# 36 transposes of the identity on TensorE ahead of the first scores

## The chip, the cores and the metric

One core of a Trainium2 chip runs the kernel. The metric is the time of one execution on the device, in microseconds (us); the median of three runs stands for the kernel. A separate profiled execution gives the trace.

## What is computed

Pooled attention over 16 heads of 1152 keys and 64 columns, then two layers of a feed-forward network over 1152 rows. Queries are averaged in pairs, so there are 576 of them for each head.

```python
def _attn_ref(q, k, v):
    q_pool = q.reshape(B, H, S // factor, factor, D).mean(axis=3)
    scores = scale * np.matmul(q_pool, k.transpose(0, 1, 3, 2))
    scores = scores - np.max(scores, axis=-1, keepdims=True)
    attn = np.exp(scores)
    attn = attn / (np.sum(attn, axis=-1, keepdims=True) + 1e-09)
    return np.matmul(attn, v)

h = x @ w_in;  g = np.maximum(0.01 * h, h);  x = g @ w_out          # first layer, 512 -> 2048 -> 512
h = x @ w_in;  g = h * np.tanh(softplus(h));  out = g @ w_out       # second layer, same sizes
```

## The kernel before

Heads are worked on in eight pairs. A pair has nine tiles of 128 rows (queries of both heads). Matrices are kept as a high part and a low part, both of type float32r, whose sum is the float32 value; this splitting is the work of ScalarE (ACT), VectorE (DVE) and GpSimd (POOL) beside the softmax.

Every engine runs its own list of instructions in program order and meets the others at semaphores. The attention part is a loop over steps. At step s, TensorE (PE) makes the scores of tile s (six matmuls, twelve for the fifth tile of a pair, in banks 0 to 2, L720), transposes the probabilities of tile s - 3 (18 transposes of 64x64, in banks 3 to 6, L733) and does a part of the values matmul of a group of tiles (bank 7, L748). Each 64x64 transpose uses one half of the array's rows, so they run in pairs. DVE takes the row maximum of tile s (L566), and makes the low parts of the transposed tiles (L571) and the reciprocals (L577, L582). ACT takes the exponential of tile s - 1 (L425) and makes the high parts (L433). POOL normalises tile s - 2 (L353).

PE can start the scores of a tile only when DVE's maximum of the tile before has emptied the banks (L715).

The first pair is special. SP issues its loads first: k of head 0 twice (L206, L207), q of head 0 twice (L208, L209), q of head 1 twice (L210, L211), k of head 1 twice (L212, L213), then v. ACT and DVE split them (L415, L420, L546, L551, L557), and POOL does the q of head 1 (L302 to L306). DVE's L557 for head 1 stands in its list after the maximum of tile 1.

For the second pair SP loads q (L234) and k (L226) in the same buffers as soon as the first are used. POOL splits them between its normalise steps: k at steps 0 to 2 (L329, L335), then v (L342, L347), the sum of q at step 4 (L313), its high and low part at step 5 (L317, L322). SP copies the results to the scores' operands (k: L243, L244; q: L253, four copies, issued once POOL's L322 is done). The scores of tile 9, the first of the second pair, wait for these copies (L699 to L701). All later pairs go the same way.

After the attention, PE runs the two layers: up (L775) and down (L802) matmuls of 384 columns, close to without a break.

PE's list begins with two waits (L685, L686): for the identity, made by POOL at L291 and L293, and for a gap in q_st that DVE sets to zero at L539. The identity is an operand of the transposes; the transposes write through `ps`, which is all eight banks. Bank 7 belongs to the values matmul.

Of the kernel before, what the change touches and what calls it, by code (L numbers as in the profile page):

```python
# [10 lines left out]
P = 128  # L11


def attention_two_mlps(nc, q, k, v, w, out):
# [8 lines left out]


    NPAIR, _, S = k.shape
    D = P // 2
    NQ = S // 2
# [24 lines left out]
    with ExitStack() as whole:  # L52
# [3 lines left out]
        def sb(stack, name, shape, dt=F32):  # L56
            return stack.enter_context(nc.sbuf_tensor(name, shape, dt))

        ps = whole.enter_context(nc.psum_tensor("ps", [P, 8, 512], F32))
# [9 lines left out]
        ident = sb(whole, "ident", [P, P])  # L69
# [614 lines left out]
        def _(pe):  # L684
            pe.wait_ge(ident_ready, 1)  # L685
            pe.wait_ge(zeroed, 1)  # L686

            def scores(tile):

                n, t = divmod(tile, PT)  # L690
                if tile == 1:
                    pe.wait_ge(q_first_lo, 2)
                if t == 0:
                    if n == 0:
                        pe.wait_ge(k_first_lo, 1)
                        pe.wait_ge(q_first_lo, 1)
                    else:
                        for j in range(2):
                            pe.wait_ge(k_moved[j], 16 * n)  # L699
                        for j in range(4):  # L700
                            pe.wait_ge(q_moved[j], 16 * n)  # L701
                if t == 4:
                    if n == 0:
                        pe.wait_ge(k_first_lo, 2)
                        pe.wait_ge(qB_lo, 1)
                    else:
                        for j in range(2, 4):
                            pe.wait_ge(k_moved[j], 16 * n)
                parts = []
                if t <= 4:  # L710
                    parts.append((2 * n % 3, t * P))
                if t >= 4:
                    parts.append(((2 * n + 1) % 3, NQ if t == 4 else NQ + GAP + D + (t - 5) * P))
                if tile >= 1:
                    pe.wait_ge(max_done, tile)  # L715
                for bank in range(3):
                    c = bank * PIECE
                    todo = [(slot, col, part) for slot, col in parts for part in range(2)]
                    for i, (slot, col, part) in enumerate(todo):
                        last = pe.matmul(ps[:, bank, 0:PIECE], q_st[:, n % 2, part, col:col + P],  # L720
                                         k_st[:, slot, c:c + PIECE], start=(i == 0), stop=(i == len(todo) - 1))
                last.then_inc(scores_ready, 1)
# [56 lines left out]
            for step in range(STEPS):  # L779
                if step < TILES:  # L780
                    scores(step)
                if 0 <= step - 3 < TILES:
                    for fill in fills_at(step - 3):
                        transpose(fill)
                if values_at(step) is not None:
                    values(*values_at(step))
                if step >= STEPS - LAG:
                    up(step - STEPS + LAG)
# [54 lines left out]
```

## Time and profile before

| | us |
|---|---|
| median of three runs | 680.97 |
| lowest and highest run | 680.58, 681.58 |
| profiled execution | 677.4 |
| its span, first to last instruction | 675.6 |
| PE busy in it | 644.4 |
| first scores matmul | 9.49 |
| first scores of the second pair | 41.35 |

The span is the time from the first to the last instruction of the profiled execution. All times in the rows below are counted from its start. PE is the matmuls, PEld the loads of the stationary operand, which overlap them. A matmul's duration in the trace includes its way through the array, so matmuls that follow one another overlap in the rows: six that take 0.34 us each can end after 1.3 us in all.

### The profile page before, as it was taken

How to read it: one execution, taken by the hardware profiler on the slowest of the kernel's cores; microseconds unless marked ns; L12 is line 12 of the kernel's file. 1: busy time of each engine (PE TensorE's matmuls, PEld its weight loads, DVE VectorE, ACT ScalarE, POOL GpSimd, SP SyncE). 2: the span in 40 equal slices, each digit the busy share in tenths (PEclk: the TensorE clock that was granted, in tenths of full speed). 3: DMA queues.
4: the chain of work that ended last, by engine and by line, in shares of the span. 5: the costliest groups of instructions: out<-in, count | busy, mean ns of one | idle time of the engine just before them, and what ended most of it. 6: DMA issues, size and time to landing. Idle time of an engine off the chain costs nothing.

```text
span 675.6 us, 12136 instructions
## 1 busy us (share of the span) xinstructions
PE 644.4 (95%) x4656; PEld 614.8 (91%) x4656; DVE 495.9 (73%) x966; ACT 359.1 (53%) x627; POOL 278.1 (41%) x227
## 2 busy tenths in 40 slices
PE   2799999999999998999999999999899999999997
PEld 2698988988898888899999999999899999999996
DVE  3798998998898983783343346446988888888886
ACT  3687887878797785431211122334654454445443
POOL 3878878787887557990000004765300000000000
PEclk9999999999999999999999999999999999999999
DMA  8656574535645003450000001332000010001001
GB/s 244 199 159 143 140 177 115 167 91 157 135 139 133 1 1 125 162 182 32 0 1 1 1 0 64 125 125 93 1 1 1 0 48 1 2 0 48 1 1 47
DMA packets 17626, 51.77 MB, mean 77 GB/s; under 512 B 2208, under 2 KB 3744, under 8 KB 17568
## 3 DMA queue, kind: packets, MB, share of 16 engines
q1 hardware_dynamic: 17568, 51.00, 26.3%
q8 instruction: 37, 0.61, 0.4%
q14 instruction: 21, 0.17, 0.1%
HBM read 32.11 MB, written 2.36 MB: 51 GB/s over the span
## 4 chain that ended last, share of the span: by engine, by line
PE 84%; DVE 6%; DMA 4%; POOL 2%; ACT 1%; issue 1%; SPq 1%; ACTq 0%; DVEq 0%
PE ps L775 28%; PE ps L802 28%; PE ps L720 12%; PE ps L748 11%; PE ps L733 5%; DVE prob L566 3%; DMA q_st<-q_raw 2%; DMA q_raw<-in_q_dram 1%; DMA w_raw<-in_w_dram 1%; SPq L253 1%; DVE numer L634 1%; POOL w_st L367 0%; POOL q_raw L322 0%; POOL prob L353 0%; DVE pT_lo L571 0%
## 5 line engine op out<-in xcount | busy, mean ns | idle before, releaser
L802 PE MATMUL ps<-g_hi,w_st 128*128 128x384 f32 x768 | 211.3, 335 | 7.4 <-DVE x_lo L662 2.8
L775 PE MATMUL ps<-x_hi,w_st 128*128 128x384 f32 x768 | 212.8, 338 | 0.0
L802 PEld LDWEIGHTS ps<-g_hi,w_st 128*128 128x128 f32 x768 | 140.2, 188 | 9.3 <-DVE g_lo L623 3.2
L367 POOL TENSOR_TENSOR w_st<-w_raw,w_st 128x512 fp32r<-128x512 f32 x64 | 89.7, 1430 | 135.9 <-ACT w_st L455 135.9
L775 PEld LDWEIGHTS ps<-x_hi,w_st 128*128 128x128 f32 x768 | 140.5, 188 | 0.0
L775 PE MATMUL ps<-x_lo,w_st 128*128 128x384 f32 x384 | 129.9, 338 | 0.0
L802 PE MATMUL ps<-g_lo,w_st 128*128 128x384 f32 x384 | 128.6, 335 | 0.0
L720 PE MATMUL ps<-k_st,q_st 128*128 128x384 f32 x480 | 101.4, 350 | 18.5 <-DVE q_st L551 9.5
L566 DVE TENSOR_SCALAR_CACHE_REDUCE prob<-ps 128x1152 f32<-128x1152 f32 x72 | 97.6, 1356 | 23.1 <-PE ps L720 22.3
L353 POOL TENSOR_SCALAR prob<-prob,recip 128x1152 f32<-128x1152 f32 x72 | 88.8, 1233 | 53.1 <-DVE recip L582 52.7
L571 DVE TENSOR_TENSOR pT_lo<-ps,pT_hi 128x640 fp32r<-128x640 f32 (+1 forms) x144 | 106.3, 750 | 2.6 <-ACT pT_hi L433 2.0
L720 PEld LDWEIGHTS ps<-k_st,q_st 128*128 128x128 f32 x480 | 85.1, 195 | 22.9 <-issue 13.5
L433 ACT CAST pT_hi<-ps 128x640 fp32r<-128x640 f32 (+1 forms) x144 | 85.1, 644 | 33.9 <-PE ps L733 33.1
L617 DVE TENSOR_TENSOR g_raw<-ps,g_raw 128x384 f32<-128x384 f32 x48 | 26.7, 556 | 94.6 <-ACT g_raw L482 94.5
L425 ACT ACTIVATE prob<-prob,negmax 128x1152 f32<-128x1152 f32 x72 | 91.1, 1265 | 7.3 <-DVE prob L566 7.3
L482 ACT ACTIVATE g_raw<-ps 128x384 f32<-128x384 f32 x48 | 23.5, 490 | 126.2 <-PE ps L775 126.2
L748 PE MATMUL ps<-pT_hi,v_cat 128*128 128x384 f32 (+1 forms) x288 | 87.1, 322 | 1.5 <-DVE x_sum L589 1.5
L748 PE MATMUL ps<-pT_lo,v_cat 128*128 128x384 f32 (+1 forms) x288 | 83.6, 310 | 0.0
L775 PEld LDWEIGHTS ps<-x_lo,w_st 128*128 128x128 f32 x384 | 72.1, 188 | 0.0
L802 PEld LDWEIGHTS ps<-g_lo,w_st 128*128 128x128 f32 x384 | 72.1, 188 | 0.0
L733 PEld LDWEIGHTS ps<-ident,prob 64*128 64x128 f32 x1296 | 46.6, 139 | 19.1 <-issue 19.0
L748 PEld LDWEIGHTS ps<-pT_hi,v_cat 128*128 128x128 f32 x288 | 54.5, 189 | 5.2 <-issue 1.7
(54 smaller groups left out, 698.1 us busy)
## 6 DMA issues: line engine op xcount, KB each, us to landing
w_raw<-in_w_dram SPq DMA_DIRECT2D x32, 512.0 KB, 3.2
q_st<-q_raw SPq DMA_DIRECT2D x28, 288.0 KB, 4.4
v_raw<-in_v_dram SPq DMA_DIRECT2D x16, 288.0 KB, 4.8
q_raw<-in_q_dram SPq DMA_DIRECT2D x7, 576.0 KB, 4.6
k_raw<-in_k_dram SPq DMA_DIRECT2D x7, 576.0 KB, 6.3
k_st<-k_hi SPq DMA_DIRECT2D x14, 288.0 KB, 3.2
k_st<-k_raw SPq DMA_DIRECT2D x14, 288.0 KB, 3.9
out_dram<-y_out SPq DMA_DIRECT2D x12, 192.0 KB, 2.2
```

Of the source, the lines that this page charges most:

```text
L353: pool.tensor_scalar(p, p, recip[:, tile % NS:tile % NS + 1], 1.0, ALU.mult, ALU.mult)\
L367: pool.tensor_tensor(w_slot(1, u % NF, c.start, c.stop), w_raw[:, u % NR, c], w_slot(0, u % NF, c.start, c.stop).bitcast(F32), ALU.subtract)\
L425: act.activation(p, p, ACT.Exp, bias=negmax[:, s], scale=-1.0, accum_out=rowsum[:, s])\
L433: act.copy(fill_at(pT_hi, fill), fill_from(fill)).then_inc(hi_done, 1)
L566: dve.tensor_scalar(prob[:, s, :].rearrange("p (c n) -> p c n", c=3), score_banks(), -QSCALE, None, ALU.mult, ALU.min, accum_out=negmax[:, ...
L571: dve.tensor_tensor(fill_at(pT_lo, fill), fill_from(fill), fill_at(pT_hi, fill).bitcast(F32), ALU.subtract).then_inc(lo_done, 1)
L617: dve.tensor_tensor(g, up_bank(u), g, ALU.max).then_inc(leaky_done, 1)
L720: last = pe.matmul(ps[:, bank, 0:PIECE], q_st[:, n % 2, part, col:col + P], k_st[:, slot, c:c + PIECE], start=(i == 0), stop=(i == len(tod ...
L733: last = pe.transpose(fill_banks(fill)[:, h, i * D:i * D + D], prob[r, tile % NS, (first + i) * P:(first + i + 1) * P], ident[r, r])
L748: last = pe.matmul(ps[:, 7, 0:width], v_cat[:, head % 4, kt, :, :].rearrange("p a d -> p (a d)"), (pT_hi, pT_lo)[part][:, kt, col:col + wi ...
L775: last = pe.matmul(up_bank(u), w_slot(a, ft, kt * P, kt * P + P), (x_hi, x_lo)[b][:, kt, tokens(bk)], start=(kt == 0 and n == 0), stop=(kt ...
L802: last = pe.matmul(down_bank(dt), w_slot(a, ft, DM + dt * P, DM + dt * P + P), (g_hi, g_lo)[b][:, u % NG, :], start=(ft == 0 and n == 0), ...
```

## The change

Between PE's two first waits and the definition of its steps stands a loop of 36 transposes. Each takes the 128x128 identity as input and as identity, and writes its result to the first 128 columns of bank 7. No result of them is read. They signal nothing and wait for nothing beyond the two waits ahead of them.

```diff
--- before.py
+++ after.py
@@ -685,6 +685,9 @@
             pe.wait_ge(ident_ready, 1)
             pe.wait_ge(zeroed, 1)
 
+            for _ in range(36):
+                pe.transpose(ps[:, 7, 0:P], ident[:, :], ident[:, :])
+
             def scores(tile):
 
                 n, t = divmod(tile, PT)
```

## Rows read from the trace of the kernel before

**Rows 1.** The page: busy time and share by engine; the chain's shares.
```profile
PE 644.4 (95%) x4656; PEld 614.8 (91%) x4656; DVE 495.9 (73%) x966; ACT 359.1 (53%) x627; POOL 278.1 (41%) x227
...
PE 84%; DVE 6%; DMA 4%; POOL 2%; ACT 1%; issue 1%; SPq 1%; ACTq 0%; DVEq 0%
```

**Rows 2.** Windows: stretch, length, busy us of PE, PEld, DVE, ACT, POOL; clock, DMA.
```profile
16.80:20.60 3.80, 2.29 (x6) 1.78 (x6) 3.09 (x6) 1.35 (x2) 2.00 (x2) 1.00 0.73 254
20.70:24.30 3.60, 3.45 (x24) 2.82 (x24) 1.45 (x5) 1.83 (x3) 3.60 (x4) 1.00 0.62 231
28.00:31.00 3.00, 2.02 (x24) 1.63 (x24) 3.00 (x7) 2.65 (x6) 2.68 (x3) 1.00 1.00 267
40.00:50.00 10.00, 10.00 (x116) 8.98 (x112) 9.85 (x22) 8.97 (x17) 6.68 (x7) 1.00 0.43 146
```

**Rows 3.** Timeline of PE, 0 to 60 us: start, us, line, operands, [idle before].
```profile
9.49 2.26 PE L720 MATMUL ps<-k_st,q_st 128*128 128x384 f32 x6 [9.49 <-DVE q_st L551]
...
20.77 2.29 PE L720 MATMUL ps<-k_st,q_st 128*128 128x384 f32 x6 [1.46 <-DVE prob L566]
22.98 1.23 PE L733 MATMUL ps<-ident,prob 64*128 64x64 f32 x18
24.60 2.35 PE L720 MATMUL ps<-k_st,q_st 128*128 128x384 f32 x12 [0.39 <-DVE prob L566]
...
28.41 1.31 PE L720 MATMUL ps<-k_st,q_st 128*128 128x384 f32 x6 [0.75 <-DVE prob L566]
...
41.35 1.23 PE L720 MATMUL ps<-k_st,q_st 128*128 128x384 f32 x6
```

**Rows 4.** By line, durations min/median/max: L720 before and after 24 us; L733 before.
```profile
L720 PE MATMUL ps<-k_st,q_st x24: 522/522/688, 9.5 to 22.5; 128*128 128x384 f32 x24
...
L720 PE MATMUL ps<-k_st,q_st x78: 333/336/444, 24.6 to 58.1; 128*128 128x384 f32 x78
...
L733 PE MATMUL ps<-ident,prob x18: 311/311/366, 23.0 to 23.9; 64*128 64x64 f32 x18
```

**Rows 5.** Timeline of the first 25 us: the identity, and two steps of DVE.
```profile
1.18 0.29 POOL L293 TENSOR_SCALAR_AFFINE_SELECT ident<-ident 128x128 f32<-128x128 f32 x1 [0.24 <-POOL ident L291]
17.00 1.35 DVE L557 TENSOR_TENSOR k_st<-k_hi,k_st 64x1152 fp32r<-64x1152 f32 x1
19.34 1.36 DVE L566 TENSOR_SCALAR_CACHE_REDUCE prob<-ps 128x1152 f32<-128x1152 f32 x1 [0.61 <-PE ps L720]
```

**Rows 6.** Timeline of POOL, from 15 to 33 us.
```profile
15.31 1.40 POOL L347 TENSOR_TENSOR v_cat<-v_raw,v_cat 128x576 fp32r<-128x576 f32 x1
18.51 1.15 POOL L329 TENSOR_SCALAR k_hi<-k_raw 128x1152 fp32r<-128x1152 f32 x1 [1.80 <-DVE k_st L557]
21.13 1.23 POOL L353 TENSOR_SCALAR prob<-prob,recip 128x1152 f32<-128x1152 f32 x1
29.93 1.23 POOL L353 TENSOR_SCALAR prob<-prob,recip 128x1152 f32<-128x1152 f32 x1 [0.32 <-DVE recip L582]
31.89 1.42 POOL L322 TENSOR_TENSOR q_raw<-q_sum,q_raw 128x576 fp32r<-128x576 f32 x1
```

**Rows 7.** By line, DMA issues L226 and L253, then min/median/max to landing.
```profile
L226 SPq DMA_DIRECT2D k_raw<-in_k_dram x1: 432/432/432, 9.5 to 9.5; - x1
DMA to landing us min/median/max: 7.7/7.7/7.7
...
L253 SPq DMA_DIRECT2D q_st<-q_raw x4: 608/722/1400, 33.3 to 35.5; - x4
DMA to landing us min/median/max: 3.3/4.6/5.3
```

**Rows 8.** The chain that ended last, at the fourth pair: start, us, what.
```profile
93.53 6.71 DMA q_st<-q_raw
100.25 0.24 issue
```

**Rows 9.** Timeline of PE, between the two layers.
```profile
476.48 0.41 PE L802 MATMUL ps<-g_hi,w_st 128*128 128x384 f32 x1 [2.83 <-DVE x_lo L662]
```

## The prediction

> **What bounds the kernel now.** I read the page first [rows 1]. TensorE (PE) is busy for 644.4 of 675.6 us, and 84% of the chain that ended last is PE's. So a change at the start pays only if it brings forward the moment from which PE has no more gaps. The windows [rows 2] show where PE is not full: 2.29 of 3.80 us from 16.8 to 20.6 us, 10.00 of 10.00 us from 40 to 50 us; before 9.49 us there is no matmul at all [rows 3]. The timeline of PE [rows 3] shows why the first part is slow. Six scores matmuls (L720, 384 columns) last 2.26 to 2.29 us in the four bursts of tiles 0 to 3 (the first and the last stand in the rows, 9.49 and 20.77 us, so one every (20.77 - 9.49) / 3 = 3.76 us), but 1.31 us in the burst of 28.41 us. The rows by line [rows 4] say the same of single matmuls: 522 ns median before 24 us, 336 ns after. That is PE's clock, 1.2 GHz against 2.4 GHz: 384 columns are 320 ns at the one and 160 ns at the other. The clock column reads 1.00 even in the slow stretches, so the level must be read from the durations. The clock rose between the transposes of 22.98 us (311 ns) and the twelve matmuls of 24.60 us (2.35 us).
>
> **What the change adds.** 36 transposes of 128x128 on PE, between its first two waits and the first scores. Nothing is removed or moved, no semaphore is added. They write columns 0 to 127 of bank 7; its first other use is the first values matmul, behind the scores of tile 6, which starts its sum anew, so nobody waits for them and they cost no later work.
>
> **When they run.** The identity is ready at 1.18 + 0.29 = 1.47 us [rows 5] (the zeroed gap, one small memset, earlier), so PE begins at about 1.55 us. PE is empty until 9.49 us, and what opens the first scores is DVE's subtraction L551 [rows 3], which does not depend on PE. The cover is therefore 7.9 us, or 7.9 / 36 = 0.22 us for each transpose.
>
> **What one transpose costs.** The trace has none of 128x128. The nearest row is the 64x64 transpose with a weight load of the same 128 columns [rows 4]: 18 of them, in nine pairs, last 1.23 us at the low clock [rows 3], so a pair takes (1.23 - 0.31) / 8 = 0.115 us. The weight load sets that pace (128 columns at 1.2 GHz are 0.107 us), and a pass of 128 columns is as long. I take 0.11 us: 36 x 0.11 = 4.0 us, from 1.55 to 5.5 us. From above, if load and pass do not overlap, the price is 0.22 us, and they end at 9.5 us, just inside the cover. From below it is half of 0.115 us, at the high clock throughout, ending at 3.6 us. Within these bounds the added work costs the end nothing; if one took more than 0.22 us, every further 0.01 us would delay the first scores by 0.36 us.
>
> **What it can give back.** Only the clock. Suppose that it is high at 9.49 us and stays so. A tile is a burst of PE and then DVE's maximum, 3.76 us together, of which 3.76 - 2.26 = 1.50 us are not PE's; with 1.31 us for the burst it is 2.8 us. Tile 2's burst then starts at 9.49 + 2 x 2.8 = 15.1 us instead of 9.49 + 2 x 3.76 = 17.0 us: 1.9 us saved. DVE does L557 at that moment (17.00 us before, 1.35 us long [rows 5]), so it ends at 16.4 us instead of 18.35. Then come two small DVE steps, 19.34 - 0.61 - 18.35 = 0.38 us, and the maximum of tile 2 at 16.8 instead of 19.34 us, now held by DVE itself. Tile 3's burst starts at 16.8 + 1.4 = 18.2 instead of 20.77 us, and its maximum ends at 18.2 + 2.8 = 21.0 us instead of 20.77 + 3.76 = 24.5 us. Scores are now 3.5 us ahead. Next comes POOL. Its split of the next keys (L329, 18.51 us) waited for the subtraction of L557; that would now be done at 16.4 us and POOL is free at 16.71 us [rows 6]. But the keys it splits were issued at 9.5 us and took 7.7 us to land [rows 7], that is about 17.2 us, so POOL gains 18.51 - 17.4 = 1.1 us, not 2.0. From there POOL has no idle time until 29.6 us; the 0.32 us it then waited for DVE (29.93 us row) goes too, because DVE is as far ahead as PE, over 2 us: 1.4 us. PE loses some of its lead to POOL: tile 0 is normalised by 21.13 + 1.23 - 1.1 = 21.3 us [rows 6], its transposes take 0.8 us at the high clock, and tile 4's scores follow at 22.1 instead of 24.60 us [rows 3]. PE is 2.5 us ahead. The last gate is tile 9, the first of the second pair. It needs four copies of q (L253), which SP issues when POOL's L322 (31.89 us) has ended: 31.89 + 1.42 = 33.3 us before [rows 6, 7], 31.9 us now. The last is issued at 35.5 us and lands 5.3 us later, 40.8 us [rows 7], now 39.4 us. Where this gate sets the chain, PE starts 0.24 us after the landing [rows 8]: 39.65 us. Tile 9 started at 41.35 us [rows 3], so the shift that remains is 41.35 - 39.65 = **1.7 us**. PE alone would have had 2.5 us. After it PE is full [rows 2], later copies of q depend on POOL and DVE steps that wait for PE's tiles, and the shift stays to the end.
>
> The bounds on this gain: if the copies' landing does not move at all because of other traffic, only 0.3 us remain (I do not expect it: the copies are asked for by POOL's end alone); if they did not gate at all, 2.5 us. I take 1.7 us.
>
> **Against the measured times.** The profiled execution took 677.4 us with a span of 675.6; the runs have a median of 680.97 (680.58 to 681.58), 3.6 us more, which no view explains. The sum against the profiled execution is 677.4 - 1.7 = 675.7 us; I carry the difference over: 680.97 - 1.7 = **679.3 us**, or 0.25% less.
>
> **Does the clock rise, and is it still high at 9.49 us?** For the rise: bursts of 2.26 us in 3.76 us did not raise it three times in a row; the fourth, followed by transposes so that PE was busy almost without a break from 20.77 to 24.21 us (3.45 of 3.60 us [rows 2]), did. The new stretch is 4.0 us without a break. For staying: PE idled 2.83 us ahead of the matmul of 476.48 us [rows 9], and that one took 0.41 us, where the first of a burst at the low clock took 0.69 (the longest in [rows 4]). At 0.11 us each the new gap is 9.49 - 5.5 = 4.0 us, more if the clock rises on the way and the rest runs faster; no row has such a gap. At 0.22 us each there is hardly a gap.
>
> **Rivals.**
> - *The clock falls back in the gap.* It rises by 5.5 us or so and is low again at 9.49 us. Then the profile is that of before with 36 transposes in an idle stretch: 681.0 us. For it: 4.0 us is longer than any idle stretch that the trace shows as harmless. Against it: 2.83 us was harmless, and if a transpose costs more than 0.11 us the gap shrinks. The Trainium skill (TensorE: Matmul & The Clock Gate, section Why this matters for your kernels) warns that an idle gap between bursts sends the clock back to its low level, and by that rule this rival, with no gain, would be the forecast.
> - *Transposes do not raise the clock.* Also 681.0 us. Against it: what distinguished the fourth burst from the three before it was the 18 transposes behind it [rows 3]. For it: those matmuls and transposes stood together, and no row has transposes alone. The Trainium skill (TensorE: Matmul & The Clock Gate, section Part 4: PE-mode transpose) says that transpose mode does not count as activity in the way matmuls do; by the skill nothing is gained, by the row of 22.98 us the 1.7 us are.
> - *It is high at first and falls among the thin early bursts.* With only tile 0 fast, POOL still starts at 17.4 us, but DVE and PE are 1.0 us ahead instead of 2.5: about 680.0 us. Against it: the stretch from 28 to 31 us has PE busy for 2.02 of 3.00 us and stayed high [rows 2].
> - *Slower: the transposes outlast their cover.* The place is PE's queue ahead of the first scores. If each took what a 384-column matmul takes at the low clock, (2.26 - 0.52) / 5 = 0.35 us [rows 3, 4], they would end at 1.55 + 12.6 = 14.15 us, 4.7 us late. With the clock high, the path over L557, POOL and the copies gives back 2.0 + 0.32 + 0.47 (the slack of the copies at 41.35 us, 0.5) less 0.24, some 2.6 us: 2.1 us slower, 683.1 us. It decides from (7.9 + 2.6) / 36 = 0.29 us each. Against it: the 64x64 rows are at 0.115 us.
>
> **How the numbers follow.** High clock kept: 0.50; falls in the gap: 0.22; transposes don't count: 0.13; falls among the bursts: 0.05; outlast the cover: 0.07; something unforeseen, as likely up as down: 0.03. About 0.2% (1.4 us) is what a measurement can tell from no change. The 1.7 us of the first case are so near to it that I give 0.43 of its 0.50 to faster, with 0.02 of the rest, and 0.07 to same. Faster 0.45, same 0.45, slower 0.10. The range reaches from 678.2 (2.5 us gained, and a little for the spread of the runs) to 681.8 (no gain, upper end of the spread); it leaves out the slow rival and the tails.
>
> **What the profile after would show.** Transposes at L689 from 1.55 us, at 0.11 us apart or less, ended by 5.5 us (9.5 at most); first scores at 9.49 us. If the clock is high there, the first six last 1.31 us, matmuls at about 336 ns instead of 522; if not, 2.26 us, and one of the first two rivals holds; transposes that turn twice as fast midway tell that the clock rose and fell. POOL's L329 at 17.4 us and tile 9's scores at 39.65 us test the 1.7 us. I would be wrong above all if the gap is too long for the clock, or if PE's lead is lost at POOL or at the copies of q in a way other than reckoned.

## The result and the profile after

The changed kernel is faster, and by more than predicted. Five executions had a median of 677.97 us (676.47 to 679.30) against 681.43 us for the kernel before (680.58 to 681.58): ratio 0.9949 with a 95% interval of 0.9930 to 0.9968, or 3.46 us. A second measurement on another occasion, with 12 executions against 35, gave 678.06 against 680.41 us: ratio 0.9965 (0.9947 to 0.9983), or 2.4 us. The forecast was 1.7 us, in a range down to 678.2 us; the first median lies 0.2 us below that range. Of the 3.46 us, 0.46 us is the kernel before itself: its median was 680.97 us over the three executions that the prediction had, and 681.43 us over five. The medians of 681.03 us in the table below count one execution of the kernel before at a granted clock of 0.57, which took 1043.08 us; without it they are 680.62 us, and the ratios leave it out.

The profiled execution was the slowest of the first five, 679.3 us with a span of 677.5 us, while the profile of before was of a fast one (677.4 and 675.6 us). So the two profiles do not show the gain as a difference of spans; they must be read stretch by stretch. First the page after, beside [rows 1] (busy us and share of the span by engine; the granted clock in tenths, a digit for each 40th of the span; the chain's shares):

```profile
PE 652.7 (96%) x4692; PEld 622.9 (92%) x4692; DVE 488.1 (72%) x966; ACT 358.6 (53%) x627; POOL 278.6 (41%) x227
...
PEclk8799999999999999999999999999899999999999
...
PE 85%; DVE 6%; DMA 3%; POOL 2%; ACT 1%; issue 1%; SPq 1%; ACTq 0%; DVEq 0%
```

PE has 36 matmuls more. The clock row is now below 9 in three slices, because the clock now rises early and its falls are recorded; before its first rise the row of the kernel before simply shows full clock, which its durations contradict [rows 4]. The timeline of PE in the profile after, against [rows 3]:

```profile
1.52 6.37 PE L689 MATMUL ps<-ident 128*128 128x128 f32 x36 [1.52 <-POOL ident L293]
10.09 1.28 PE L723 MATMUL ps<-k_st,q_st 128*128 128x384 f32 x6 [2.19 <-DVE q_st L551]
12.92 2.24 PE L723 MATMUL ps<-k_st,q_st 128*128 128x384 f32 x6 [1.55 <-DVE prob L566]
...
20.37 2.29 PE L723 MATMUL ps<-k_st,q_st 128*128 128x384 f32 x6 [1.46 <-DVE prob L566]
22.61 1.22 PE L736 MATMUL ps<-ident,prob 64*128 64x64 f32 x18
24.21 3.44 PE L723 MATMUL ps<-k_st,q_st 128*128 128x384 f32 x12 [0.38 <-DVE prob L566]
...
42.05 1.23 PE L723 MATMUL ps<-k_st,q_st 128*128 128x384 f32 x6
```

The transposes end at 7.9 us and the first burst runs at the high clock: 1.28 us. The second takes 2.24 us, the third and the fourth 2.29 us, as at the low clock: it has fallen again. The windows say it too (the number ahead of the DMA share is the granted clock; 0.50 is the low level, 1.2 GHz):

```profile
10.00:11.30 1.30, 1.21 (x6) 0.99 (x6) 0.63 (x1) 0.34 (x1) 0.00 (x0) 1.00 1.03 234
13.00:16.00 3.00, 2.17 (x6) 1.66 (x6) 0.80 (x1) 2.20 (x3) 2.83 (x4) 0.50 1.05 415
20.00:24.00 4.00, 3.46 (x24) 2.82 (x24) 1.85 (x6) 1.90 (x3) 4.00 (x4) 0.50 0.87 303
477.30:480.40 3.10, 3.10 (x11) 3.10 (x11) 3.03 (x7) 1.94 (x5) 0.93 (x1) 0.50 0.00 0
```

The last row is a second loss: behind the idle stretch between the layers, which in the profile before was harmless [rows 9], the clock is low for some 3 us here, and PE works on only 11 matmuls in 3.10 us. The same stretch of the kernel before:

```profile
477.00:480.00 3.00, 3.00 (x19) 3.00 (x18) 2.93 (x7) 1.84 (x5) 0.90 (x1) 1.00 0.02 5
```

The first matmul behind the idle stretch takes 0.41 us in both profiles, so its duration alone, on which the prediction leaned, does not tell whether the clock holds.

This execution also started late. The first scores came at 10.09 us, because the first q landed 0.6 us later; in the chain of waits the load of q takes 6.19 us here and 5.59 us in the profile before. In all later profiles of kernels with 36 transposes or fewer the first scores were at 9.44 to 9.83 us, so nothing shows that the transposes delay the loads.

### The profile page after: what moved, and what is told of

Read it like the earlier page. It is cut to its first block, busy times and chain, and to the rows that moved or that the text cites. A ratio compares the mean times of both kernels' runs of the same rounds, so it can differ in the third digit from the quotient of the medians.

```text
span 677.5 us, 12208 instructions
## 1 busy us (share of the span) xinstructions
PE 652.7 (96%) x4692; PEld 622.9 (92%) x4692; DVE 488.1 (72%) x966; ACT 358.6 (53%) x627; POOL 278.6 (41%) x227
## 4 chain that ended last, share of the span: by engine, by line
PE 85%; DVE 6%; DMA 3%; POOL 2%; ACT 1%; issue 1%; SPq 1%; ACTq 0%; DVEq 0%
PE ps L778 28%; PE ps L805 28%; PE ps L723 12%; PE ps L751 11%; PE ps L736 5%; DVE prob L566 3%; DMA q_st<-q_raw 2%; DMA q_raw<-in_q_dram 1%; SPq L253 1%; DVE numer L634 1%; DMA w_raw<-in_w_dram 0%; POOL w_st L367 0%; POOL q_raw L322 0%; POOL prob L353 0%; DVE pT_lo L571 0%
## 5 line engine op out<-in xcount | busy, mean ns | idle before, releaser
L566 DVE TENSOR_SCALAR_CACHE_REDUCE prob<-ps 128x1152 f32<-128x1152 f32 x72 | 97.6, 1356 | 22.9 <-PE ps L723 22.1
```

Of the source, the lines that this page charges most:

```text
L566: dve.tensor_scalar(prob[:, s, :].rearrange("p (c n) -> p c n", c=3), score_banks(), -QSCALE, None, ALU.mult, ALU.min, accum_out=negmax[:, ...
```

## Experiments

Two theories stood after the result. Theory A: the gain is the clock in the first tiles, held for one or two bursts only. Theory B: executions of one kernel differ by as much as the gain, since the clock rises and falls at other moments in each, and the comparison of two profiles (or of five executions) says little. The last column is where tile 9, the first of the second pair, starts in the one profiled execution of each kernel. The ratios are worked out from all the executions and differ by up to 0.001 from the quotient of the two medians.

| kernel | median, us | before beside it, us | ratio (95% interval) | tile 9, us |
|---|---|---|---|---|
| before, profile of the front part | | | | 41.35 |
| the change, first measurement | 677.97 | 681.43 | 0.9949 (0.9930 to 0.9968) | 42.05 |
| b_same | 679.86 | 680.41 | 0.9992 (0.9972 to 1.0012) | 43.39 |
| a_again | 678.06 | 680.41 | 0.9965 (0.9947 to 0.9983) | 41.48 |
| n12 | 680.96 | 680.41 | 1.0003 (0.9985 to 1.0020) | 43.34 |
| n48 | 678.94 | 680.41 | 0.9975 (0.9956 to 0.9995) | 42.64 |
| fill | 677.03 | 681.03 | 0.9943 (0.9921 to 0.9965) | 40.61 |
| gap | 679.87 | 681.03 | 0.9984 (0.9967 to 1.0002) | 43.12 |
| late18 | 678.74 | 681.03 | 0.9964 (0.9944 to 0.9984) | 42.00 |
| both | 677.12 | 681.03 | 0.9943 (0.9920 to 0.9965) | 41.06 |
| fillonly | 676.91 | 680.22 | 0.9952 (0.9933 to 0.9970) | 41.71 |
| fillq | 676.28 | 680.22 | 0.9948 (0.9931 to 0.9965) | 39.39 |
| n72 | 680.49 | 680.22 | 1.0012 (0.9993 to 1.0030) | 43.79 |
| best | 674.63 | 680.16 | 0.9922 (0.9908 to 0.9935) | 38.99 |

### The kernel before, again (b_same)

No edit.

> The kernel before, unchanged, so that its own executions can be read one by one. Theory A (the gain of the change is the high clock during the first score tiles): the first burst of six scores matmuls takes 2.26 us, tile 9 starts near 41.4 us, ratio to the kernel before 1.000 within 0.002. Theory B (executions of any kernel differ because the clock rises and falls at other moments): its spans scatter by 3 us or more as those of the changed kernel do, 674.7 to 677.5 us, and the difference of the two medians is partly such scatter.

Its 12 executions ranged from 677.80 to 681.32 us, and the 35 of the kernel before beside them from 677.04 to 684.17 us. The profile on which the prediction rests (677.4 us) would have been the second fastest of those 35. In its own profile PE's timeline differs from [rows 3] mainly at one place, tile 4:

```profile
20.95 2.29 PE L720 MATMUL ps<-k_st,q_st 128*128 128x384 f32 x6 [1.46 <-DVE prob L566]
23.17 1.22 PE L733 MATMUL ps<-ident,prob 64*128 64x64 f32 x18
24.79 4.18 PE L720 MATMUL ps<-k_st,q_st 128*128 128x384 f32 x12 [0.40 <-DVE prob L566]
28.90 0.94 PE L733 MATMUL ps<-ident,prob 64*128 64x64 f32 x18
30.43 1.31 PE L720 MATMUL ps<-k_st,q_st 128*128 128x384 f32 x6 [0.58 <-DVE prob L566]
...
43.39 1.23 PE L720 MATMUL ps<-k_st,q_st 128*128 128x384 f32 x6
```

The twelve matmuls of tile 4 take 4.18 us, not the 2.35 us of [rows 3]: here the clock rises during the next transposes, behind tile 4 instead of ahead of it. Tile 9 starts 2.0 us later, 0.2 us of it from the first scores, which came at 9.68 us. Among the kernels below whose early bursts are slow as well, n12 has the same 4.18 us, and gap takes 4.03 us and starts tile 9 at 43.12 us. Of four profiles with slow early bursts, only the one in the front part has the early rise. Both theories hold a part: the ratio is 1 as A expects (though not tile 9 at 41.4 us), and the scatter is as large as B says. How often the kernel before has the early rise is not known: one profile shows one execution.

The front part is not the only source of the scatter. From tile 9 to the end of the span the profiles of this section and of the result take 633.2 to 636.0 us. In 11 of the 14 profiles PE idles for 2.83 to 2.85 us between the layers. Where the clock held there (before, b_same, a_again, late18, fill) this rest took 633.2 to 634.6 us; where it fell (the profile after, n12, n48, n72, fillonly, fillq) 634.2 to 636.0 us. The two kinds overlap, so the fall is a part of the scatter and not all of it.

### The change, again (a_again)

No edit against the changed kernel.

> The changed kernel again. Theory A: ratio 0.995 as before, 3.4 us faster, and the first burst takes 1.3 us in the profile. Theory B: the ratio moves towards 1.000 when both kernels run on the same chip in the same call, and the mean granted clock of an execution (0.985 to 0.995 so far) orders the spans.

The gain is there with the kernels side by side, 2.4 us, so it is no scatter. It came out smaller than the 3.4 us of Theory A, whose value the interval (1.2 to 3.6 us) still holds. The mean granted clock orders the times only loosely: 678.87 to 679.77 us at 0.985, 675.71 to 679.44 us above it. But it shows that the rise and the fall are no accident of one profile: it is 0.985 to 0.992 in all 12 executions, and never under 0.995 in the 35 of the kernel before, whose low stretch ahead of the first rise is not recorded. The timeline of the profiled one shows two fast bursts, then the fall:

```profile
1.53 7.02 PE L689 MATMUL ps<-ident 128*128 128x128 f32 x36 [1.53 <-POOL ident L293]
9.53 1.28 PE L723 MATMUL ps<-k_st,q_st 128*128 128x384 f32 x6 [0.99 <-DVE q_st L551]
12.37 1.28 PE L723 MATMUL ps<-k_st,q_st 128*128 128x384 f32 x6 [1.55 <-DVE prob L566]
15.11 2.29 PE L723 MATMUL ps<-k_st,q_st 128*128 128x384 f32 x6 [1.46 <-DVE prob L566]
...
22.75 4.21 PE L723 MATMUL ps<-k_st,q_st 128*128 128x384 f32 x12
```

Tile 4 is as slow as in b_same, yet starts 2.04 us earlier (22.75 against 24.79 us), and tile 9 is 1.91 us earlier. One fast burst brings the next forward by some 1 us, two by 2 us. Here neither POOL nor the copies of q take that away; in n72, below, the copies do hold tile 9.

### Fewer, more, later (n12, n48, late18, n72)

```diff
-            for _ in range(36):
+            for _ in range(12):
```

> 12 transposes instead of 36. At the 0.213 us that one took in the profile after they end at 1.52 + 2.6 = 4.1 us. Theory A: too short to raise the clock or to keep it, the first burst takes 2.26 us and the time is that of the kernel before, ratio 0.999 to 1.001. A rival, that the work on PE as such helps (any early activity): a part of the gain, ratio near 0.997.

```profile
1.53 2.82 PE L689 MATMUL ps<-ident 128*128 128x128 f32 x12 [1.53 <-POOL ident L293]
9.62 2.26 PE L723 MATMUL ps<-k_st,q_st 128*128 128x384 f32 x6 [5.27 <-DVE q_st L551]
```

No gain, and a slow first burst behind an idle stretch of 5.27 us. The low pace can be read here: (2.82 - 0.42) / 11 = 0.218 us a transpose. A low level is recorded only once the clock has been high, and in this profile it is recorded (0.50 from 9 to 20 us): so here the clock rose and had fallen again before the scores, as that rival of the prediction says. But this is the one execution of 12 in which it did. Its mean granted clock is 0.982; the other 11 have 0.997 to 1.000, as most executions of the kernel before, so no low stretch was recorded at their start, and the clock had not risen ahead of it. In most executions, then, 12 transposes fail because they do not raise the clock at all.

48 instead of 36:

> 48 transposes. With the pace of the profile after (0.213 us until the clock rose, 0.109 us then) they end near 9.1 us, so that the idle gap ahead of the first scores is under 1.5 us instead of 2.2 us. Theory A: clock high at the first scores in every execution, ratio as with 36 or better, 0.993 to 0.996. The rival that more transposes get in the way of the first scores: they outlast the cover where the clock rises late, first scores 0.3 to 1 us later, ratio 0.997 or more.

```profile
1.52 7.01 PE L689 MATMUL ps<-ident 128*128 128x128 f32 x48 [1.52 <-POOL ident L293]
9.86 1.28 PE L723 MATMUL ps<-k_st,q_st 128*128 128x384 f32 x6 [1.33 <-DVE q_st L551]
12.70 2.26 PE L723 MATMUL ps<-k_st,q_st 128*128 128x384 f32 x6 [1.55 <-DVE prob L566]
```

One fast burst. The ratio, 0.9975, is the one that the rival gave, but not by its mechanism: the transposes end at 8.53 us and the first scores are not late. It lies 0.001 above that of 36, and the intervals overlap widely, so no order of the two is shown. Theory A gave 0.993 to 0.996, and the interval reaches down to 0.9956.

18 transposes that begin only when the second load of k has landed:

```diff
-            for _ in range(36):
+            pe.wait_ge(k_twice[1], 16)
+            for _ in range(18):
```

> 18 transposes, begun when the second load of k has landed (5.5 us), so that they end near 9.4 us at the low clock and no idle gap is left. Theory A (two things are needed, a rise and no long gap after it): the clock is high at the first burst as with 36, ratio 0.996 to 0.998. Rival (the number matters): 18 are too few to raise it in time, first burst 2.26 us, ratio 0.999 to 1.001.

```profile
5.80 4.08 PE L690 MATMUL ps<-ident 128*128 128x128 f32 x18 [5.80 <-DMA k_raw<-in_k_dram]
9.57 1.60 PE L724 MATMUL ps<-k_st,q_st 128*128 128x384 f32 x6
12.72 1.28 PE L724 MATMUL ps<-k_st,q_st 128*128 128x384 f32 x6 [1.55 <-DVE prob L566]
15.46 1.31 PE L724 MATMUL ps<-k_st,q_st 128*128 128x384 f32 x6 [1.46 <-DVE prob L566]
...
15.30 1.43 POOL L347 TENSOR_TENSOR v_cat<-v_raw,v_cat 128x576 fp32r<-128x576 f32 x1
...
15.44 2.50 DVE L557 TENSOR_TENSOR k_st<-k_hi,k_st 64x1152 fp32r<-64x1152 f32 x1
```

Half as many transposes, placed against the first scores, give the same ratio (0.9964) as 36. The clock rises inside the first burst (1.60 us) and tiles 1 and 2 are fast; the mean clock is 0.985 to 0.992 in all 12 executions, as in a_again, so it rose early in each. Here the first scores themselves carry on the work that raises the clock. So 36 are not needed if PE goes from the transposes into the scores without a gap. The last two rows are taken up under fill.

72 transposes:

> 72 transposes ahead of the first scores instead of 36. At 0.213 us until the clock rises near 6 us and 0.109 us after they end at 11.5 to 12 us, so the first scores come 2 to 2.5 us late. By the prediction's slow rival a delay up to 2.6 us is given back if the clock stays high through the early tiles; it does not stay high, so more of it should show: ratio 0.999 to 1.002, against 0.995 to 0.997 with 36. Rival (the delay is hidden because tile 9 waits for the copies of q anyway): ratio as with 36.

```profile
1.53 10.53 PE L689 MATMUL ps<-ident 128*128 128x128 f32 x72 [1.53 <-POOL ident L293]
11.81 1.29 PE L723 MATMUL ps<-k_st,q_st 128*128 128x384 f32 x6
14.66 1.30 PE L723 MATMUL ps<-k_st,q_st 128*128 128x384 f32 x6 [1.55 <-DVE prob L566]
17.41 2.29 PE L723 MATMUL ps<-k_st,q_st 128*128 128x384 f32 x6 [1.46 <-DVE prob L566]
...
43.79 1.29 PE L723 MATMUL ps<-k_st,q_st 128*128 128x384 f32 x6 [0.93 <-DMA q_st<-q_raw]
```

They outlast the cover: first scores at 11.81 us, 2.2 us late, and the gain of the two fast bursts is used up (ratio 1.0012, no difference). That is the slow rival's mechanism. What is given back is about the delay of 2.2 us: tile 9 starts at 43.79 us against 43.39 us in b_same. There it has waited 0.93 us for the copies of q.

### Holding the clock through the early bursts (fill, fillonly)

```diff
                 if step < TILES:
                     scores(step)
+                if step < 4:
+                    for _ in range((10, 10, 14, 10)[step]):
+                        pe.transpose(ps[:, 7, 0:P], ident[:, :], ident[:, :])
```

> The changed kernel with further transposes of the identity into bank 7 behind the scores of tiles 0 to 3 (10, 10, 14 and 10). Theory A: the thin bursts let the clock fall after tile 0 or 1; with PE busy between them it stays high, all four bursts take 1.3 us, tile 9 starts at 39.5 to 40.0 us (it was 41.5 to 42.0 with the change alone), held then by the copies of q; ratio to the kernel before 0.993 to 0.995. Rival B: what is lost with the change alone is not the clock but POOL and the copies of q: bursts are fast and tile 9 still starts at 41 us or later, ratio 0.996 to 0.998. Rival C: the extra transposes delay the next scores by up to 0.7 us each where the clock is low: ratio above 0.998.

```profile
9.61 1.29 PE L723 MATMUL ps<-k_st,q_st 128*128 128x384 f32 x6 [1.17 <-DVE q_st L551]
10.74 1.26 PE L787 MATMUL ps<-ident 128*128 128x128 f32 x10
12.45 1.28 PE L723 MATMUL ps<-k_st,q_st 128*128 128x384 f32 x6 [0.46 <-DVE prob L566]
...
18.23 1.32 PE L723 MATMUL ps<-k_st,q_st 128*128 128x384 f32 x6 [0.20 <-DVE prob L566]
...
22.40 2.35 PE L723 MATMUL ps<-k_st,q_st 128*128 128x384 f32 x12
...
40.61 1.30 PE L723 MATMUL ps<-k_st,q_st 128*128 128x384 f32 x6 [1.18 <-DMA q_st<-q_raw]
```

This is the case that the prediction forecast: all bursts fast, the clock high throughout. In all seven executions the mean clock is 0.997 or 1.000, against 0.985 to 0.992 in a_again; the same holds for the 33 executions of both, fillonly, fillq and best (0.995 or more). The ratio of 0.9943 is 3.9 us, and the prediction's walk can be tested. Tile 3 was reckoned at 18.2 us and starts at 18.23; tile 4 at 22.1, starts at 22.40. Tile 9 was reckoned at 39.65 us, held by the copies of q, and starts at 40.61, held by them for 1.18 us. The gate is right and 1.0 us too early. The rows of DVE and POOL, beside [rows 5, 6], show a third of it:

```profile
15.17 1.36 DVE L557 TENSOR_TENSOR k_st<-k_hi,k_st 64x1152 fp32r<-64x1152 f32 x1
...
15.30 2.50 POOL L347 TENSOR_TENSOR v_cat<-v_raw,v_cat 128x576 fp32r<-128x576 f32 x1
17.78 1.14 POOL L329 TENSOR_SCALAR k_hi<-k_raw 128x1152 fp32r<-128x1152 f32 x1
...
30.79 1.43 POOL L322 TENSOR_TENSOR q_raw<-q_sum,q_raw 128x576 fp32r<-128x576 f32 x1
```

L347, a row that was 1.40 us, takes 2.50 us, and L329 starts at 17.78 instead of the reckoned 17.4 us, by that row and no longer by the load. The profiles agree on when L347 is long. In the kernel before DVE's L557 starts at 17.00 us, after L347 has ended at 16.71 us, and both are short. With the scores ahead the two overlap, and the one that starts later is long: L347 2.50 us here (L557 began 0.13 us before it), L557 2.50 us in late18 (it began 0.14 us after L347), L557 1.94 us in the profile after, where it begins 0.72 us before L347 ends. The two behave as if they took turns. The prediction moved L557 forward by 1.9 us and left L347 at 1.40 us; that is the cost it missed. It makes POOL's L322 end at 32.22 instead of 31.9 us. The rest is DMA: the last copy lands 5.9 us after its issue, before 5.3 us [rows 7].

The same without the 36 ahead:

> Only the transposes between the first bursts (10, 10, 14, 10 behind tiles 0 to 3), without the 36 ahead of them. PE is idle until 9.5 us and busy nearly without a break from there. Theory A: the first burst takes 2.26 us and the clock rises during the next 3 to 7 us; until then each filler of ten takes 2.1 us and delays the next burst by some 0.7 us; tile 9 near 41 to 42 us, ratio 0.996 to 0.998. Rival: the 36 are of no use beside the others, ratio 0.993 to 0.995 as with both.

```profile
9.59 2.26 PE L720 MATMUL ps<-k_st,q_st 128*128 128x384 f32 x6 [9.59 <-DVE q_st L551]
11.65 2.29 PE L784 MATMUL ps<-ident 128*128 128x128 f32 x10
13.64 1.37 PE L720 MATMUL ps<-k_st,q_st 128*128 128x384 f32 x6
...
41.71 1.28 PE L720 MATMUL ps<-k_st,q_st 128*128 128x384 f32 x6 [1.95 <-DMA q_st<-q_raw]
```

The first filler is slow too (ten in 2.29 us), the burst behind it is not (1.37 us): the clock rose between them. The ratio is 0.9952 (Theory A gave it 0.996 to 0.998, and the interval reaches to 0.9970), as good as with both within the intervals. Tile 9 waits 1.95 us for the copies of q. That the 36 still add something beside the fillers is not shown.

### The copies of q (fillq)

The filled kernel, with POOL's steps on the next q ahead of those on v of head 1, for the first pair only:

```diff
-                    if n < NPAIR:
+                    if 0 < n < NPAIR:
                         hi_of_v(2 * n + 1)
-                if t == 3 and n < NPAIR:
+                if t == 3 and 0 < n < NPAIR:
                     lo_of_v(2 * n + 1)
-                if t == 4 and more:
+                if t == (4 if n else 3) and more:
                     sum_q(n + 1)
-                if t == 5 and more:
+                if t == (5 if n else 4) and more:
                     hi_of_q(n + 1)
                     lo_of_q(n + 1)
+                if n == 0 and t == 5:
+                    hi_of_v(1)
+                    lo_of_v(1)
...
                     move_k(n + 1, 0)
-                    load_v(2 * n + 3)
+                    if n:
+                        load_v(2 * n + 3)
                     move_k(n + 1, 1)
                     move_q(n + 1)
+                    if not n:
+                        load_v(3)
```

> The filled kernel, with POOL's steps on the first q of the next pair moved ahead of its steps on v of head 1, and SP's copies of q ahead of the load of v that waits for them. In the filled kernel PE waited 1.18 us for the copies at tile 9 (40.61 us). Theory: this gate is what holds tile 9; with it opened some 2 us earlier tile 9 starts at 39.3 to 39.6 us, where PE is ready, ratio 0.992 to 0.994, or 0.0015 less than the filled kernel. Rival: another wait takes its place (the values of head 1, or the loads of the pair after), ratio as the filled kernel or above.

```profile
39.39 1.23 PE L729 MATMUL ps<-k_st,q_st 128*128 128x384 f32 x6
```

The wait is gone and tile 9 starts at 39.39 us, 1.2 us earlier. The ratio, 0.9948, does not show it: 676.28 us is the lower median, but the intervals of the two ratios are nearly the same. In its profile the clock fell between the layers.

### The idle stretch between the layers (gap, both, best)

```diff
+                if u == NM + 3:
+                    for _ in range(22):
+                        last = pe.transpose(ps[:, 3, BLK:512], ident[:, :], ident[:, :])
                 last.then_inc(up_ready, 1)
```

> The kernel before with 22 transposes in the idle stretch of PE between the two layers (near 474 us), and nothing at the start. In the profiles where the clock fell there the time from this stretch to the last matmul was 200.6 us, and 199.05 us where it did not. Theory: part of the scatter of any kernel here is this fall; without it the slow executions lose 1.6 us, spread of the spans under 4 us, ratio 0.998 to 1.000. Rival: the transposes delay the signal to ACT and cost time: above 1.000.

> The 36 transposes, those between the first bursts, and the 22 between the layers. If the two effects are independent the ratio is that of the filled kernel less 0.001: 0.992 to 0.994. If the fall between the layers does not matter: the ratio of the filled kernel.

The 22 transposes fill the stretch of [rows 9] to 0.45 us, here in gap:

```profile
474.92 2.56 PE L779 MATMUL ps<-ident 128*128 128x128 f32 x22
477.93 0.41 PE L805 MATMUL ps<-g_hi,w_st 128*128 128x384 f32 x1 [0.45 <-DVE x_lo L662]
```

The matmul behind them is not late: it starts 434.8 us after tile 9, as in b_same (478.22 and 43.39 us). Alone they are not told apart from no change (0.9984, up to 1.0002), and both is no better than fill; in its profile the clock fell near 257 us instead, where the attention part ends. With everything:

> All of it: the 36 transposes, those between the first bursts, the reordered q of the second pair, and the 22 transposes between the layers. In the profile of the kernel with the reordered q tile 9 started at 39.4 us and the clock fell once between the layers, worth 1.6 us where it happens. If the 22 hold the clock there, spans reach 672.9 to 674 us and the ratio is 0.992 to 0.994; if other places of the kernel take over as places where it falls, as in the profile of the kernel with both fillers (257 us), the ratio is that of the kernel with the reordered q, 0.9948 within its interval.

674.63 us, ratio 0.9922 (0.9908 to 0.9935), and its six executions lie within 1.6 us. Five of the six have a clock of 1.000. The fastest kernel of the study: 5.5 us less than before, 2 to 3 us more than the change alone. Its interval meets that of fillq (0.9931 to 0.9965), so what the 22 transposes add to the rest is not shown.

## Why the prediction was right or wrong

Two steps that bear on the time failed. "Suppose that it is high at 9.49 us and stays so" did not come true: the clock fell after one or two bursts. And the 41.35 us from which the 1.7 us were counted was the tile 9 of an execution in which the clock had risen early; in the others with slow early bursts it is 43.12 to 43.39 us. Both ends of 41.35 - 39.65 were some 2 us too early (tile 9 starts at 41.48 and 42.05 us with the change), so the errors cancel: against b_same tile 9 moved by 1.3 to 1.9 us. That this holds the 1.7 us is luck.

- **When the transposes run: right.** They began at 1.52 us and ended inside the cover.
- **Their price: mis-sized by a factor of two.** I took 0.11 us from the pairs of 64x64 [rows 4] and 0.22 us as the upper bound. The measured pace is 0.218 us at the low clock, and (1.26 - 0.27) / 9 = 0.110 us at the high one (the ten of fill at 10.74 us). That is the upper bound, what load and pass cost if they do not overlap. The step failed where I held the 64x64 pair to be the nearest case. That its two halves hide one another, and a full-size transpose has no second half, fits the two prices, but no run here tests it. The error cost nothing and helped: the gap ahead of the scores was 2.19 us in the profile after and 2.56 us at most with 36 transposes, not 4.0.
- **Transposes raise the clock: right,** and the second rival falls. In the profile after there is nothing but transposes on PE before the first scores; most of the 36 last 421 ns, the last ones 272 ns, and the scores behind them run at the high level. The prediction took a doubled pace midway as a sign that the clock rose and fell; here it rose and was still high at the scores. The Trainium skill (TensorE: Matmul & The Clock Gate, section Part 4: PE-mode transpose) says that transpose mode does not engage the high clock; the runs disagree, with 1.28 against 2.26 us for the first burst.
- **The clock is still high at the first scores: right** in every profile with 36 or more, at gaps of up to 2.6 us (2.56 us in both). With 12 and a gap of 5.27 us it had fallen, in the one of 12 executions in which it had risen at all. The Trainium skill (TensorE: Matmul & The Clock Gate, section Why this matters for your kernels), which warns of idle gaps between bursts, agrees with that case.
- **It stays high through the early bursts: wrong.** This was the condition of the 1.7 us, and its rival had 0.05. It fell among bursts of 1.3 us in 2.8 us: behind one burst in the profile after and in n48, behind two in a_again and n72, behind three in late18. I had taken the stretch from 28 to 31 us as evidence (2.02 busy of 3.00 us); the bursts are thinner than that. With the bursts filled it stayed, and only then did the reckoned gate at tile 9 appear.
- **The reference: wrong.** The sum was made against a profile in which tile 4 already ran fast (2.35 us), and was then taken off the median of other executions. In the other three profiles with slow early bursts tile 4 took 4.03 to 4.18 us. Against b_same (43.39 us) the change gains 1.3 us (42.05) to 1.9 us (41.48) by tile 9, although the clock falls again. I had noted that the runs took 3.6 us more than the profiled execution and carried it over as a constant; b_same shows that the times of a kernel spread by such an amount, and a part of the 3.6 us is the clock. Had the clock held, as in fill, the gain by tile 9 would have been 43.39 - 40.61 = 2.8 us, more than the 1.7.
- **The size.** 2.4 us, with an interval from 1.2 to 3.6 us, holds the forecast of 1.7 and agrees with the 1.3 to 1.9 us by tile 9. The 3.46 us of the first five executions puts the median 0.2 us outside the range. Its lower end allowed for 2.5 us and a little spread; a reference that is itself 2 us early was not in it. What the 3.46 us hold beyond 1.9 us stays open. No profile shows it in the front part, and the rest behind tile 9 scatters by 2.8 us between profiles, so sampling can be a part of it. The first five executions also hold two with a mean clock of 0.995, higher than in any of the 12 of a_again, and these are the two fastest (676.47 and 676.72 us).
- **The gate of the copies of q: right in kind, not reached by this change.** With the clock held it came at 40.61 instead of 39.65 us: 0.3 us from POOL's L347, the rest from the copies, which took longer to land.

## What to carry to other kernels

Before a sum is made against one profile, ask which of its rows depend on when PE's clock rose, and what the sum would be had it risen a burst later: here that alone moved tile 9 by some 2 us, more than the forecast gain. Where every execution lists its mean clock, look at all of them: one profile of n12 suggested a rise that 11 of its 12 executions did not have. Work that warms the clock must reach close to the real work, and the real work must be dense enough to keep it; if it is not, filling its gaps is worth as much as the warm-up (0.9952 against 0.9965, with overlapping intervals). When one engine's work moves forward, check what it will now overlap with: a row that was short may be long there. Once the clock no longer holds PE, the next gate (here a chain of splits and copies) is soon met; opening it moved tile 9 by 1.2 us, which the times of fillq alone do not yet show.

## What was not expected of the hardware

A 128x128 transpose of float32 takes 0.218 us at the low clock and 0.110 us at the high one when they follow one another, at the low level about twice the 0.115 us that a pair of 64x64 takes. An idle stretch of nearly the same length between the layers, 2.83 to 2.85 us, cost the clock in six of the eleven profiles that have it (11 matmuls in 3.10 us after it in the profile after) and not in the other five (19 in 3.00 us in the kernel before). And POOL's L347 and DVE's L557, 1.40 and 1.35 us when apart, did not overlap freely: whichever started later took up to 2.54 us (L347 in both).
